# First network in 9 chunks of 512 tokens instead of 12 of 384, attention in pairs of 64-token groups, residual added in place

## The diff under test

The chunk size NT goes from 384 to 512 tokens, so there are 9 chunks, of four pairs of groups each. `scores`, `turn`, `values` and the softmax work on a pair (twice the columns, twice the matmuls in one block). The pairs' scores come at hidden tiles 1, 3, 5 and 7 in place of single groups at 2 to 7, the transposes one tile later, the values two tiles later. The queries, keys and values have two slots of a pair in place of six of a group; the first chunk's third and fourth pair have places of their own. `x_cur` is copied at tile 2 in place of 1, after the store of the chunk before it; the residual is added into `x_cur` itself, and that is stored. In the start phase the order of loads, scores and values changes too.

```diff
-NT = 384
+NT = 512
 GC = NT // QC
 NC = T // NT
-NG = T // QC
+GP = GC // 2
+G2 = 2 * QC
+NG = T // G2
...
-SCORE_AT = {g + 2: g for g in range(GC)}
+SCORE_AT = {2 * g + 1: g for g in range(GP)}
 TURN_AT = {f + 1: g for f, g in SCORE_AT.items()}
 VALUE_AT = {f + 2: g for f, g in SCORE_AT.items()}
+KEEP_AT = 2
...
-    SLOTS = GC
-    qv_sb = place("qv_sb", [SLOTS, 2 * 4 * QC])
-    k_sb = place("k_sb", [SLOTS, 4 * QC])
+    SLOTS = 2
+    qv_sb = place("qv_sb", [SLOTS, 2 * 4 * G2])
+    k_sb = place("k_sb", [SLOTS, 4 * G2])
...
-    prob = place("prob", [2, 4 * QC])
+    prob = place("prob", [4 * G2])
...
-    x2_out = place("x2_out", [KC, NT])
...
-            for gl_ in range(GC):
+            for gl_ in range(GP):
                 load_group(0, gl_)
-                if gl_ == GC // 2 - 1:
+                if gl_ == 1:
                     load_w1(0)
-                if gl_ == GC - 2:
                     load_w2(0)
...
             def scores(c, gl_):
...
-                for p in range(4):
+                for p in range(8):
                     cols = slice(p * QC, (p + 1) * QC)
                     for h in (slice(0, 64), slice(64, 128)):
...
-                for t in range(2):
+                for t in range(4):
...
             def values(c, gl_):
...
-                for i in range(KC):
-                    cols = slice(i * QC, (i + 1) * QC)
+                for p in range(8):
+                    g, i = divmod(p, KC)
+                    to = slice(i * G2 + g * QC, i * G2 + (g + 1) * QC)
...
-            for n in range(GC + 1):
-                if n + 2 < GC:
-                    scores(0, n + 2)
+            for n in range(GP + 1):
                 if n >= 1:
                     values(0, n - 1)
-                if n < GC:
+                    if n + 1 < GP:
+                        scores(0, n + 1)
+                if n < GP:
                     turn(0, n)
...
             def keep_x(j):
                 act.wait_ge(hl_done, j * FT + 1)
-                act.wait_ge(x_done, j * GC + GC)
+                act.wait_ge(x_done, j * GP + GP)
+                act.wait_ge(x2_stored, j * 16 + 16)
                 nc.scalar.copy(x_cur[:, :, :], x_next[:, :, :]).then_inc(x_copied, 1)
...
-                    if f == 1:
+                    if f == KEEP_AT:
                         keep_x(j)
...
             def residual(j):
                 dve.wait_ge(x_copied, j + 1)
-                dve.wait_ge(x2_stored, j * 16 + 16)
                 for d in range(KC):
                     dve.wait_ge(ffn2_done, j * KC + d + 1)
-                    nc.vector.tensor_tensor(x2_out[:, d, :], ps_out(d), x_cur[:, d, :], ALU.add).then_inc(x2_done, 1)
+                    nc.vector.tensor_tensor(x_cur[:, d, :], ps_out(d), x_cur[:, d, :], ALU.add).then_inc(x2_done, 1)
```

More of the change, by code:

```diff
@@ L77, in build @@
     eps, any_root = place("eps", [1]), place("any_root", [1])
-    row_max, row_sum, row_inv = place("row_max", [2, 4]), place("row_sum", [2, 4]), place("row_inv", [2, 4])
+    row_max, row_sum, row_inv = place("row_max", [2, 8]), place("row_sum", [2, 8]), place("row_inv", [2, 8])
     def split_weight(name, shape):
@@ L91, in build @@
     rest_at = used[0]
-    SLOTS = GC
-    qv_sb = place("qv_sb", [SLOTS, 2 * 4 * QC])
-    k_sb = place("k_sb", [SLOTS, 4 * QC])
+    SLOTS = 2
+    qv_sb = place("qv_sb", [SLOTS, 2 * 4 * G2])
+    k_sb = place("k_sb", [SLOTS, 4 * G2])
     prob_at = used[0]
-    prob = place("prob", [2, 4 * QC])
+    prob = place("prob", [4 * G2])
     probT_at = used[0]
-    probT = place("probT", [2, 4 * QC])
+    probT = place("probT", [4 * G2])
     ln_hi, ln_lo = at("ln_hi", [NT], F32R, prob_at), at("ln_lo", [NT], F32R, probT_at)
@@ L110, in build @@
     late_at = used[0]
+    qv_first = at("qv_first", [GP - SLOTS, 2 * 4 * G2], F32, late_at)
+    k_first = at("k_first", [GP - SLOTS, 4 * G2], F32, late_at + (GP - SLOTS) * 4 * 2 * 4 * G2)
+    prob_first = at("prob_first", [4 * G2], F32, late_at + (GP - SLOTS) * 4 * 3 * 4 * G2)
     xnh, xnl = place("xnh", [KC, NT], F32R), place("xnl", [KC, NT], F32R)
@@ L147, in ps_val @@
         n = ACC + gl_ % 2 if isinstance(c, int) and c == 0 else ATT
-        return ps[:, n, 0:4 * QC]
+        return ps[:, n, :]
     def ps_hid(f):
@@ L154, in ps_score, with prob_at_group, group_at @@
         n = HID if isinstance(c, int) and c == 0 and gl_ % 2 else SCO
-        return ps[:, n, 0:4 * QC]
+        return ps[:, n, :]
+    def prob_at_group(c, gl_):
+        return prob_first if isinstance(c, int) and c == 0 and gl_ % 2 else prob
+    def group_at(c, gl_):
+        if isinstance(c, int) and c == 0 and gl_ >= SLOTS:
+            return qv_first[:, gl_ - SLOTS, :], k_first[:, gl_ - SLOTS, :], first_in[gl_ - SLOTS], 32
+        n = gl_ // SLOTS * 32
+        return qv_sb[:, gl_ % SLOTS, :], k_sb[:, gl_ % SLOTS, :], qkv_in[gl_ % SLOTS], (
+            n + 32 if isinstance(c, int) and c == 0 else c * (32 * GP // SLOTS) + n)
     ps_mean = ps[:, SCO, 0:NT]
-    ps_att = ps[:, ATT, 0:4 * QC]
+    ps_att = ps[:, ATT, :]
     def ps_gate(f):
@@ L171, in build @@
     qkv_in = [sem(f"qkv_in{i}") for i in range(SLOTS)]
+    first_in = [sem(f"first_in{i}") for i in range(GP - SLOTS)]
     weights_in = [sem(f"weights_in{i}") for i in range(2 * F1 // D + 2)]
@@ L246, in load_group @@
             def load_group(c, gl_):
[L248 to L251, removed]
+                g = c * GP + gl_
+                if not (isinstance(c, int) and c == 0):
+                    sp.wait_ge(value_done, g - SLOTS + 1)
+                qv_to, k_to, landed, _ = group_at(c, gl_)
+                sp.dma_start(qv_to, qv[g]).then_inc(landed, 16)
+                sp.dma_start(k_to, kk[g]).then_inc(landed, 16)
             w1_tiles, w2_tiles = w1.rearrange("(k p) n -> p k n", p=P), w2.rearrange("(f p) n -> p f n", p=P)
@@ L366, in scores @@
             def scores(c, gl_):
-                pe.wait_ge(qkv_in[gl_], c * 32 + 32)
-                need(pe, sub_done, gl_ - 1 if isinstance(c, int) else c * GC + gl_)
+                qv_of, k_of, landed, count = group_at(c, gl_)
+                pe.wait_ge(landed, count)
+                need(pe, sub_done, gl_ - 1 if isinstance(c, int) else c * GP + gl_)
                 by_quarters()
-                for p in range(4):
+                for p in range(8):
                     cols = slice(p * QC, (p + 1) * QC)
                     for h in (slice(0, 64), slice(64, 128)):
-                        mm = nc.tensor.matmul(ps_score(c, gl_)[h, cols], qv_sb[h, gl_, cols], k_sb[h, gl_, cols],
+                        mm = nc.tensor.matmul(ps_score(c, gl_)[h, cols], qv_of[h, cols], k_of[h, cols],
                                               start=True, stop=True)
@@ L379, in turn @@
             def turn(c, gl_):
-                pe.wait_ge(prob_done, c * GC + gl_ + 1)
+                pe.wait_ge(prob_done, c * GP + gl_ + 1)
                 if isinstance(c, int):
@@ L384, in turn @@
                 else:
-                    pe.wait_ge(x_done, c * GC + gl_)
-                for t in range(2):
-                    mm = nc.tensor.transpose(ps_att[:, t * P:(t + 1) * P], prob[:, gl_ % 2, t * P:(t + 1) * P],
+                    pe.wait_ge(x_done, c * GP + gl_)
+                for t in range(4):
+                    mm = nc.tensor.transpose(ps_att[:, t * P:(t + 1) * P], prob_at_group(c, gl_)[:, t * P:(t + 1) * P],
                                              ident[:, :])
@@ L391, in values @@
             def values(c, gl_):
-                pe.wait_ge(probT_done, c * GC + gl_ + 1)
+                pe.wait_ge(probT_done, c * GP + gl_ + 1)
                 if isinstance(c, int):
                     need(pe, x_done, gl_ - 1)
+                qv_of = group_at(c, gl_)[0]
                 by_quarters()
-                for i in range(KC):
-                    cols = slice(i * QC, (i + 1) * QC)
+                for p in range(8):
+                    g, i = divmod(p, KC)
+                    to = slice(i * G2 + g * QC, i * G2 + (g + 1) * QC)
                     for u in (slice(0, 64), slice(64, 128)):
-                        mm = nc.tensor.matmul(ps_val(c, gl_)[u, cols],
-                                              qv_sb[u, gl_, (4 + i) * QC:(5 + i) * QC],
-                                              probT[u, gl_ % 2, cols], start=True, stop=True)
+                        mm = nc.tensor.matmul(ps_val(c, gl_)[u, to],
+                                              qv_of[u, (8 + p) * QC:(9 + p) * QC],
+                                              probT[u, p * QC:(p + 1) * QC], start=True, stop=True)
                 mm.then_inc(value_done, 1)
@@ L462, in _ @@
             scores(0, 1)
-            for n in range(GC + 1):
-                if n + 2 < GC:
-                    scores(0, n + 2)
+            for n in range(GP + 1):
                 if n >= 1:
                     values(0, n - 1)
-                if n < GC:
+                    if n + 1 < GP:
+                        scores(0, n + 1)
```

(52 more changed lines are left out.)

## What the kernel has to compute

```python
def _attn_ref(q, k, v):
    B, H, S, D = q.shape          # 8, 8, 576, 64
    chunk = 64
    ...
    scores = scale * np.matmul(q_c, k_c.transpose(0, 1, 2, 4, 3))
    scores = scores - np.max(scores, axis=-1, keepdims=True)
    attn = np.exp(scores)
    attn = attn / (np.sum(attn, axis=-1, keepdims=True) + 1e-09)
    out = np.matmul(attn, v_c)
    ...
def _moe_ref(x, g_ln, w_ch1, w_ch2):
    mu = np.mean(x, axis=-1, keepdims=True)
    var = np.mean((x - mu) ** 2, axis=-1, keepdims=True)
    xn = (x - mu) / np.sqrt(var + 1e-06) * g_ln
    ch = np.maximum(xn @ w_ch1, 0.0) @ w_ch2
    return (x + ch).astype(np.float32)
def _moe2_ref(x, w_in, conv_w, w_out):
    h = np.maximum(x @ w_in, 0.0)
    ... # conv_out: three taps of conv_w along the tokens
    gate = 1.0 / (1.0 + np.exp(-conv_out))
    return (h * gate @ w_out).astype(np.float32)
```

## Where the time went without the edit

| what | before |
|---|---|
| device time, median of 3 | 1389.83 us |
| span of the profiled execution | 1388.3 us |
| TensorE (PE) busy | 1350.2 us, 97% |
| VectorE (DVE) busy | 753.7 us, 54% |
| ScalarE (ACT) busy | 409.1 us, 29% |
| GpSimd (POOL) busy | 176.8 us, 13% |
| chain that ended last | PE 93%, DVE 4%, ACT 1%, issue 1%, DMA 1% |
| 128x384 matmuls of the first network | 6 groups of 768, mean 335 to 348 ns |
| HBM read and written | 50.35 MB and 18.87 MB |

### Profiler output for the unedited kernel

One profiled execution on the slowest core, in us unless ns is written; L12 is line 12 of the kernel. 1 busy time (PEld: TensorE's weight loads), 2 busy tenths in 40 slices (PEclk: granted clock), 3 DMA queues, 4 the chain that ended last, 5 costly groups with the idle time before them and its releaser, 6 DMA issues.

```text
span 1388.3 us, 24359 instructions
## 1 busy us (share of the span) xinstructions
PE 1350.2 (97%) x9540; PEld 1276.7 (92%) x9540; DVE 753.7 (54%) x1321; ACT 409.1 (29%) x768; POOL 176.8 (13%) x137
## 2 busy tenths in 40 slices
PE   4899999999999999999999999999889999999999
PEld 3799999999999999999999999999879899899997
DVE  6655454454535354553545454512975776686671
ACT  3533122222213132222223131211633342333330
POOL 3430000000000000000000000040632232232230
PEclk7899999999999999999999999999999999999999
DMA  9120201011110201011110100032201011101101
GB/s 341 50 58 23 67 12 56 23 57 34 36 54 23 68 23 57 11 58 33 45 45 34 57 23 0 5 113 84 69 8 58 27 53 57 50 30 57 38 16 53
DMA packets 42588, 69.62 MB, mean 50 GB/s; under 512 B 3648, under 2 KB 19008, under 8 KB 42560
## 3 DMA queue, kind: packets, MB, share of 16 engines
q1 hardware_dynamic: 36224, 59.80, 13.0%
q10 hardware_dynamic: 6336, 9.44, 1.9%
HBM read 50.35 MB, written 18.87 MB: 50 GB/s over the span
## 4 chain that ended last, share of the span: by engine, by line
PE 93%; DVE 4%; ACT 1%; issue 1%; DMA 1%; SPq 0%; POOL 0%; DVEq 0%
PE ps L357 29%; PE ps L358 28%; PE ps L359 28%; PE ps L400 3%; PE ps L375 2%; DVE conv L824 1%; PE ps L387 1%; DMA k_sb<-in_kk 1%; DVE y_second L813 0%; DVE xc L738 0%; DVE gl L830 0%; PE ps L409 0%; PE ps L408 0%; DVE conv L821 0%; PE ps L413 0%
## 5 line engine op out<-in xcount | busy, mean ns | idle before, releaser
L749 DVE SCALAR_TENSOR_TENSOR hl<-ps,hh 128x384 fp32r<-128x384 f32 x192 | 107.0, 557 | 375.9 <-ACT hh L558 375.9
L357 PE MATMUL ps<-xnh,w1h 128*128 128x384 f32 x768 | 267.1, 348 | 3.8 <-DVE xnl L744 3.8
L357 PE MATMUL ps<-hh,w2h 128*128 128x384 f32 x768 | 262.9, 342 | 0.0
L358 PE MATMUL ps<-hl,w2h 128*128 128x384 f32 x768 | 257.7, 336 | 0.0
L359 PE MATMUL ps<-hh,w2l 128*128 128x384 f32 x768 | 257.5, 335 | 0.0
L359 PE MATMUL ps<-xnh,w1l 128*128 128x384 f32 x768 | 257.5, 335 | 0.0
L358 PE MATMUL ps<-xnl,w1h 128*128 128x384 f32 x768 | 257.5, 335 | 0.0
L558 ACT ACTIVATE hh<-ps 128x384 fp32r<-128x384 f32 x192 | 93.9, 489 | 393.6 <-PE ps L359 393.6
L357 PEld LDWEIGHTS ps<-xnh,w1h 128*128 128x128 f32 x768 | 144.6, 188 | 10.0 <-DVE xnl L744 4.0
L824 DVE SCALAR_TENSOR_TENSOR conv<-h_pad,cw_sb,conv 128x576 f32<-128x576 f32 x128 | 144.1, 1126 | 1.4
L358 PEld LDWEIGHTS ps<-xnl,w1h 128*128 128x128 f32 x768 | 144.8, 188 | 0.0
(11 more groups left out here) (87 smaller groups left out, 2052.0 us busy)
## 6 DMA issues: line engine op xcount, KB each, us to landing
qv_sb<-in_qv SPq DMA_DIRECT2D x72, 256.0 KB, 2.7
k_sb<-in_kk SPq DMA_DIRECT2D x72, 128.0 KB, 2.5
x_scratch<-x_out ACTq DMA_DIRECT2D x12, 768.0 KB, 3.8
y_raw<-x_scratch SPq DMA_DIRECT2D x8, 1152.0 KB, 5.9
out<-o_sb SPq DMA_DIRECT2D x36, 256.0 KB, 2.0
w_raw<-in_w SPq DMA_DIRECT2D x8, 1024.0 KB, 12.4
wi_raw<-in_w_in SPq DMA_DIRECT2D x1, 2048.0 KB, 7.9
wo_raw<-in_w_out SPq DMA_DIRECT2D x1, 2048.0 KB, 8.3
```

The costliest lines, as they stand in the source:

```text
L357: nc.tensor.matmul(o, wh, xh, start=first, stop=False)
L358: nc.tensor.matmul(o, wh, xl, start=False, stop=False)
L749: nc.vector.scalar_tensor_tensor(hl[:, f % RING, :], ps_hid(f), 0.0, hh[:, f % RING, :].bitcast(F32), ALU.max, ALU.subtract).then_inc(hl_d ...
```

## Forecast, written ahead of the run

The prediction took TensorE to bound the kernel: 1389.8 - 16 (matmuls) - 16 (breaks) + 4 (new wait) + 4 (start phase) + 1.5 (last store), about 1367, pair blocks perhaps saving a little more; it forecast 1365 us, range 1356 to 1376.

## On the chip

Change in run time: -1.0%.

The kernel after takes 1375.01 us (median of 4 runs, 1372.77 to 1375.16) against 1389.24 us before (4 runs); the ratio is 0.9897, with a 95% interval of 0.9885 to 0.9909. That is 14 us faster. The profiled execution of after is the quickest of its four (1372.77 us, span 1370.9 us; the other three took 1375.0 to 1375.2), so the two traces lie 17.4 us apart and the medians 14.2.

The account below looks back on a forecast made before the run.

Parts of the forecast that it names:

- The term of the matmuls: First network on TensorE: 3456 matmuls of 512 columns instead of 4608 of 384 save about 16 us.
- The term of the interruptions: First network's chunks: fewer attention breaks in the matmul row, an estimated 0.34 us of each fixed; 16 us saved.
- The new wait: Chunks with scores at tile 1: one `up` (2.7 us) before transposes needing about 3.2 us; 0.5 us each, 4 us over eight.
- The feared further stop: ScalarE copy at tile 2 and late transposes stop TensorE over 4 us in each of eight chunks: about 1394 us.
- The step that failed: Start phase, 512 tokens instead of 384: a third more on the normalisation's part, about 4 us longer.
- The last store: Last residual and its store, which the gated network waits for, grow by some 1.5 us.

## Review

### Why the prediction held, and where it was too hopeful

The forecast of 1365 us, in a range of 1356 to 1376, had the direction right, and 1375.01 us lies just inside its upper end; 14 us were gained where 24 to 25 were forecast. The forecast's terms against the two traces: the first network 28 us less (16 for fewer and longer matmuls, 16 for fewer breaks, which are the places where attention interrupts the row of big matmuls, less 4 for a new wait), measured 29.9; the start phase 4 us more, measured 12.4; the last store 1.5 us more, measured 0.1. So what makes the kernel faster was forecast rightly, and a miss of 8.4 us in the start phase fitted into a range that reached 11 us above the forecast; by the medians it did so with 1 us to spare, which is luck. The terms are read from the traces, which lie 17.4 us apart; three of the four runs of the kernel after took some 2.3 us longer than the traced one, and where they spent it isn't known.

**What made the kernel faster: less fixed cost on TensorE in the first network.** TensorE sets the end there; a chunk is all matmuls at a granted clock of 1.00. The first network shrank from 918.8 to 889.0 us, 29.9 us, and two causes of about the same size were each tried alone. With 512 tokens and single groups the first network took 901.5 us, 17.3 us less; with pairs and 384 tokens it took 900.9 us, 17.9 us less. The two don't add up: 35.2 us would be 5.3 more than the kernel after gained. TensorE's idle time in the chunks with attention explains 3.7 of them: 1.1 us before, none with pairs alone, 2.3 with 512 tokens alone, 4.8 with both. The breaks explain 1.4: their number falls from 88 to 44 with pairs alone and to 80 with 512 tokens alone, 52 fewer in sum, but to 40 with both, which is 48 fewer, at 0.34 us each. The residual added in place and the later copy of x were part of all these kernels and weren't tried alone.

**The term of the matmuls was right.** The prediction read 0.1736 us for a matmul of 384 columns and 0.226 for one of 512, and so a saving of about 16 us for 3456 matmuls instead of 4608. The kernel after has 0.227 us. At a granted clock of 1.00 a step is the columns at 2.4 GHz (160 and 213 ns) plus some 13 ns that every matmul pays again, and 288 columns fit too (120 ns plus 13; the steps of the gated network are 0.133 us); 1152 matmuls fewer save it 1152 times, 15 us. The Trainium skill (TensorE: Matmul & The Clock Gate, "Back-to-back issue gap") gives N/2.4 + 2.5 ns for an isolated gap at the higher clock; the trace agrees with the slope, but shows 13 ns where the page has 2.5. The same section of the Trainium skill gives about 131 ns per matmul at N=512 as a sustained figure; this kernel's chunks show 227 ns, so here the measurement decides.

**The term of the interruptions was right in size.** The prediction took 0.34 us of each break in the row of big matmuls for fixed, and 16 us less a wait for the whole. A block of one group's scores costs 0.81 us and of a pair's 1.28, measured both with pairs alone at 384 and in the kernel after. Twice 0.81 less 1.28 is the fixed part, 0.34 us. With pairs alone a chunk fell from 77.2 to 75.6 us. Of these 1.6 us, four breaks fewer explain 1.36; the rest isn't assigned. Transposes have hardly any fixed part (0.22 us for two, 0.43 for four).

**The new wait was there, in the size forecast.** Scores at hidden tile 1 leave one `up` before the transposes; TensorE stood 0.46 us for the normalised pair in each of seven whole chunks (3.2 us) and 1.6 us in the first, 4.8 us in all, against a forecast of 0.5 us a chunk and 4 us in all. The feared further stop, by the copy of x at tile 2 ahead of the transposed copy, doesn't show: this wait for the normalised pair is the only one of TensorE in the list of waits from 150 to 850 us.

**The step that failed: the start phase was put at 4 us, and took 12.4.** The first matmul of the first network came at 59.87 us instead of 47.50. The prediction scaled only the normalisation of the first chunk by a third. Three things make up the 12.4 us:

- The normalisation, from its first mean (the step right after the attention) to the first matmul of the first network: 19.18 us instead of 16.40, so 2.8 us and not 4. The scaling itself took 5.39 us for 512 columns and 5.43 for 384, so the one operation that the prediction quoted didn't grow at all; VectorE's others did (the reciprocal from 2.55 to 3.35 us).
- Two more groups of attention in front of everything: with 512 tokens, single groups and the old start order that first mean came at 36.78 us instead of 31.10, which is 5.7 us. The prediction left this term out, though a larger first chunk has more groups. The 5.7 us are a net: a group came round every 3.7 us there, so two more are 7.4 us, and a stop of 2.6 us for a load in front of the fourth group's scores was only in the kernel before.
- Lost overlap, 3.9 us. In the new start order the next scores stand behind the values on TensorE; VectorE takes their maximum before it normalises the pair at hand, and the pairs run through one ring of 8.5 us. With nothing changed but the scores ahead of the values again, the mean came at 36.75 us instead of 40.69, and the kernel took 1370.1 us instead of 1375.0. Not all of it need be the order: TensorE's granted clock was higher in that start phase (0.71 against 0.56 in its second half), and a new stop of 5.26 us for the third pair's load hid a part of the gain.

2.8 + 5.7 + 3.9 make 12.4; the first mean with single groups and the old order (36.78 us) and with pairs and scores ahead (36.75) agrees to 0.03 us, though each has stops and an order of its own, so the split between the last two terms is a rough one. The third was in the diff, and the prediction did not follow what each engine does next in that loop. The order of the loads is a separate matter: with the pairs loaded ahead of the weights as well, the first matmul came at 53.40 us and the kernel took 1367.3 us.

**The last store was put at 1.5 us and can't be found in the end.** The first ReLU of the gated network came 5.85 us after its first matmul instead of 4.68, and at its first output tile the delay was still there (52.74 us after the first matmul instead of 51.67). The whole gated network took 422.06 us against 421.97; what gave the microsecond back wasn't tried, and it is below the 2.4 us by which executions of the kernel after differ (in the traces of all six kernels the gated network took 421.2 to 422.4 us).

**What the sum hides.** Each of the two changes to the first network is worth some 17 us in it alone, but the larger chunk also lengthens the start phase, the only stretch in which no matmuls of the networks fill the waits between the steps of attention. Pairs with 384 tokens took 1368.5 us, and pairs with 512 tokens and the same start order 1367.3 us: 11.1 us less in the first network (889.78 against 900.88), 9.0 us more before it (53.40 against 44.43). That leaves 2.1 us, of which the gated network, whose work is the same in both, took 1.1 back in these two traces (422.42 against 421.29). Beside the pairs, the larger chunk is worth about 1 us, hardly more than runs of one kernel differ by.

### What to carry to other kernels

Where one engine is busy without a gap, count its instructions and its changes of kind of work, and read the fixed part of each from two sizes that the trace already has. A larger tile of a pipelined loop also makes its first pass larger, whose waits nothing fills (here 9.0 us more before the loop for 11.1 us less in it): cost the fill phase for the new number of groups, and not just the operations whose shape grows. When a diff reorders calls in a start loop, write down for each engine what it does next: a VectorE that takes work in program order turned one late block of scores into a ring through three engines.

### What the runs showed of the hardware that was not expected

- The scaling in the start phase (L738 before, L762 after, four operations) took 5.43 us for 384 columns and 5.39 us for 512. In the loop, where GpSimd did nothing, the same four took 2.20 us for 384 columns and 2.74 us for 512. In both start phases GpSimd was splitting weights meanwhile, and in the trace the two engines keep step. In the kernel before, GpSimd's operations start 1.54 to 1.55 us apart, and so do ScalarE's casts, each of which waits for one of the four; single ones of the four last up to 1.62 us, against 0.61 in the loop. After, two starts of GpSimd lie 1.68 us apart, and the casts 1.67 and 1.68. That fits an operation of VectorE waiting for one of GpSimd's each time, which would make the time independent of the columns; no run without GpSimd's work was made. Timelines of the kernel before, first VectorE in the loop, then GpSimd and ScalarE in the start phase:

```profile
195.77 2.54 DVE L735 RECIPROCAL ln_sum<-ln_sum 128x384 f32<-128x384 f32 x1
198.35 2.20 DVE L738 SCALAR_TENSOR_TENSOR xc<-xc,g_sb,ln_sum 128x384 f32<-128x384 f32 x4
```

```profile
43.44 1.58 POOL L231 TENSOR_TENSOR w2l<-w_raw,w2h 128x512 fp32r<-128x512 f32 x1
43.93 0.51 ACT L553 CAST xnh<-xc 128x384 fp32r<-128x384 f32 x1 [1.03 <-DVE xc L738]
44.98 1.57 POOL L231 TENSOR_TENSOR w1l<-w_raw,w1h 128x512 fp32r<-128x512 f32 x1
45.47 0.51 ACT L553 CAST xnh<-xc 128x384 fp32r<-128x384 f32 x1 [1.03 <-DVE xc L738]
```

- Joining two blocks of 64x64 matmuls into one saves 0.34 us at each join, and joining two pairs of transposes next to nothing (twice 0.22 us against 0.43).
- The 13 ns between big matmuls are there at a granted clock of 1.00 only. At 0.50, which is 1.2 GHz, ten steps of 384 columns from 48.02 to 51.22 us of the kernel before take 0.320 us each, and eight of 512 columns (54.42 to 57.83 us of the kernel with all pairs loaded first) 0.426: just the columns at 1.2 GHz, with nothing on top. In each of the six kernels some 8 to 12 of the first 20 big matmuls ran so. TensorE in the kernel before:

```profile
48.02 0.52 PE L359 MATMUL ps<-xnh,w1l 128*128 128x384 f32 x1
...
51.22 0.38 PE L357 MATMUL ps<-xnh,w1h 128*128 128x384 f32 x1
```
